# Windowed attention ahead of two expert layers: half-contraction score products, and scale, mask and row maximum in one VectorE instruction

## The chip, the core and the metric

The kernel runs on one core of a Trainium2 chip. A core has five engines that run their own instruction queues and wait for one another by semaphores: TensorE (matrix products into PSUM), VectorE, ScalarE, GpSimd and SyncE, whose queue only issues DMA transfers here. The metric is the device time of one execution in microseconds (us). Lower is better.

## The reference

Three stages follow one another on 2304 tokens (4 batches of 576) with 512 features (8 heads of 64).

```python
scores = scale * np.matmul(q, k.transpose(0, 1, 3, 2))          # scale = 64 ** -0.5
mask_plain = (rel >= 0) & (rel < window)                        # window = 32; heads 0 to 3
mask_dil = (rel >= 0) & (rel < window * dilation) & (rel % dilation == 0)   # heads 4 to 7
scores = np.where(masks[None, :, :, :], scores, -1000000000.0)
scores = scores - np.max(scores, axis=-1, keepdims=True)
attn = np.exp(scores)
attn = attn / (np.sum(attn, axis=-1, keepdims=True) + 1e-09)
x = np.matmul(attn, v)                     # then to tokens x features
# a layer of 8 experts, of which each token takes its best two (gates with noise)
# a gated layer: (silu(x @ w_gate) * (x @ w_val)) @ w_out, 512 to 1536 to 512
```

## The kernel before

The attention stage is cut into 24 tiles (6 of each batch) of 96 queries for all 8 heads. A query sees at most 32 keys, so a tile needs 128 keys; the tokens of the dilated heads are sorted by residue, so that their keys are neighbours too. The two heads of a pair lie in the two halves of the 128 partitions: K of a pair is one 128 x 128 block, and Q is stored twice, each time with the other head's half filled with zeros (memsets at L666 to L668), so that a product over all 128 partitions gives one head's scores. The products are fp32, which TensorE runs as two weight loads and two matmuls each.

Every engine runs the same sequence of steps, `step` for tile t, written out for the first and last tiles and looped in between; the order inside a step is written by hand, and it mixes work of different tiles:

- SyncE (L342 to L368): loads K and both halves of Q of tile t+2 once the scores of t are done, stores 128 zero rows of `ysort` in every second looped step (L348 to L352, 9 stores in all; rows that no expert tile may have written are read later), stores the rows of tile t-3 in three pieces, loads V of t+1. Before the steps it issues the masks, K and Q of tile 0 and the constants (L328 to L341). After the steps it loads the router's logits (L372 to L386).
- TensorE (L408 to L456): for each half s of the heads four score products of tile t (L418 to L421, into a PSUM bank of its own) and four turns of the probabilities of t-1 (L427); then four turns of the output x of t-2 (L435), eight value products of t-1 (L445), the router's logits of t-2 (L454). The logits need the turned x copied to SBUF, and the next step's scores stand behind them.
- VectorE (L634 to L664): for each half, scale and mask in one instruction over 4 x 128 columns (L643) and the row maximum of the four heads (L650); then the normalization of tile t-1 (L655, L657, L661).
- ScalarE (L859 to L887): copies the turned probabilities of t-1 (L866), copies the turned x of t-2 (L881), runs four exponentials of tile t (L874), copies the logits of t-2 (L885, L886), runs the other four exponentials.
- GpSimd (L1029 to L1034) splits the weights of the first two experts during attention.

After attention VectorE works out the routing (L691 to L768), ScalarE waits for the zero stores (L914) ahead of the first expert tile, then 43 expert tiles run, and then six groups of the gated layer.

Of the kernel before, what the change touches and what calls it, by code (L numbers as in the profile page):

```python
# [24 lines left out]
ALU = mybir.AluOpType  # L25
ACT = mybir.ActivationFunctionType
AX = mybir.AxisListType
P = 128
# [5 lines left out]
QT = 96  # L34
# [13 lines left out]
MT = (2 * N + E * (P - 1)) // P  # L48
ROW = 16 + D + 16
# [30 lines left out]
def build(nc, qt, kt, vt, cb, cm, cf, cr, ch, wgn, noise, wexp, wffn, out, xrows, xsort, ysort):  # L80
    ctx = ExitStack()
    with ctx:
# [31 lines left out]
        nmax = sb("nmax", [QT, HEADS])  # L114
        rsum = sb("rsum", [QT, 2, PAIRS])
# [32 lines left out]
        q_sb = [part(HEADS * QT).rearrange("p (s a i) -> p s a i", s=2, a=PAIRS) for _ in range(2)]  # L148
# [71 lines left out]
        q_zero = sem("q_zero")  # L220
# [3 lines left out]
        rowmax = sem("rowmax")  # L224
# [91 lines left out]
        def _(sp):  # L316
# [3 lines left out]
            def load_q(t, u):  # L320
                for s in range(2):
                    rows = slice(HEAD * s, HEAD * (s + 1))
                    sp.dma_start(q_sb[u][rows, s], qt[bass.ds(t, 1), rows].rearrange("o p (a i) -> p (o a) i", a=PAIRS)).then_inc(qk_in[u], 16)
# [3 lines left out]

            sp.dma_start(masks, cm).then_inc(mask_in, 16)  # L328
            load_k(0, 0)
            sp.wait_ge(q_zero, 1)  # L330
            load_q(0, 0)
# [5 lines left out]
            sp.wait_ge(q_zero, 2)  # L337
# [4 lines left out]
            def step(j, u, j3, c):  # L342
# [5 lines left out]
                if not isinstance(t, int) and u == 0:  # L348


                    sp.wait_ge(z_made, 1)
                    sp.dma_start(ysort[bass.ds((j + (MT + 1 - TILES // 2)) * P, P), :], zeros).then_inc(z_out, 16)  # L352
# [33 lines left out]
            load_logits(slice(early_tt, TT))  # L386

# [19 lines left out]
        def _(pe):  # L407
            def step(j, u, j3, c):  # L408
                t = 2 * j + u
                if exists(t):  # L410
                    pe.wait_ge(qk_in[u], 48 * (j + 1))
                if isinstance(t, int) and t == 1:
                    pe.wait_ge(const_in, 32)
                for s in range(2):
                    if exists(t):
                        if after(t):
                            pe.wait_ge(masked, 2 * t - 1 + s)
                        for a in range(PAIRS):  # L418
                            mm = pe.matmul(ps_s[s][0:QT, a * P:(a + 1) * P], q_sb[u][:, s, a, :], k_sb[u][:, a, :],  # L419
                                           start=True, stop=True)  # L420
                        mm.then_inc(scores, 1)  # L421
                    if exists(t - 1):
                        pe.wait_ge(expd, 2 * t - 1 + s)
                        if exists(t - 2):
                            pe.wait_ge(p_copied, 2 * t - 3 + s)
                        for a in range(PAIRS):
                            mm = pe.transpose(ps_pt[:, s, a * QT:(a + 1) * QT], probs[1 - u][:, PAIRS * s + a, :],  # L427
                                              ident[0:QT, 0:QT])
                        mm.then_inc(p_turned, 1)
# [203 lines left out]
        def _(dve):  # L633
            def step(j, u, j3, c):  # L634
                t = 2 * j + u
                if exists(t):
                    for s in range(2):
                        dve.wait_ge(scores, 2 * t + s + 1)
                        if exists(t - 2):
                            dve.wait_ge(p_turned, 2 * t - 3 + s)  # L640
                        pr = probs[u][:, PAIRS * s:PAIRS * (s + 1), :]

                        nc.vector.scalar_tensor_tensor(  # L643
                            out=pr.rearrange("p a k -> p (a k)"), in0=ps_s[s][0:QT, :], scalar=HEAD ** -0.5,
                            in1=masks[:, bass.ds((2 * (j % 3) + u) * PAIRS * P, PAIRS * P)],
                            op0=ALU.mult, op1=ALU.add).then_inc(masked, 1)
                        dve.wait_ge(masked, 2 * t + s + 1)
                        if exists(t - 1):
                            dve.wait_ge(expd, 2 * t - 1 + s)
                        nc.vector.tensor_reduce(nmax[:, PAIRS * s:PAIRS * (s + 1)], pr, AX.X, ALU.max,  # L650
                                                negate=True).then_inc(rowmax, 1)
# [14 lines left out]
            for u in range(2):  # L666
                nc.vector.memset(q_sb[u][HEAD:P, 0], 0.0)
                nc.vector.memset(q_sb[u][0:HEAD, 1], 0.0).then_inc(q_zero, 1)  # L668
# [189 lines left out]
        def _(act):  # L858
            def step(j, u, j3, c):  # L859
# [9 lines left out]
                def exponentials(s):  # L869
                    if exists(t):  # L870
                        act.wait_ge(rowmax, 2 * t + s + 1)
                        for h in range(PAIRS * s, PAIRS * (s + 1)):
                            pr = probs[u][:, h, :]
                            e = nc.scalar.activation(pr, pr, ACT.Exp, bias=nmax[:, h:h + 1])  # L874
                        e.then_inc(expd, 1)

                if exists(t - 2):
                    act.wait_ge(x_turned, t - 1)
                    if exists(t - 3):
                        act.wait_ge(logits, t - 2)  # L880
                    nc.scalar.copy(xT_sb, ps_xt[:, 0:DC * QT].rearrange("p (c i) -> p c i", c=DC)).then_inc(x_copied, 1)  # L881
# [32 lines left out]
            act.wait_ge(z_out, 16 * (TILES // 2 - 3))  # L914
# [81 lines left out]
        def _(pool):  # L996
# [32 lines left out]
            pool.wait_ge(qk_in[0], 48)  # L1029
# [82 lines left out]
def constants():  # L1112
# [8 lines left out]
    for t in range(TPB):  # L1121
        for a in range(PAIRS):
# [3 lines left out]
            masks[:, t, a] = np.where(ok, 0.0, -1e9)  # L1126
# [65 lines left out]
```

## Time and profile before

| | |
|---|---|
| median of 3 runs | 1205.48 us (1201.16 to 1205.67) |
| span of the profiled execution | 1202.9 us |
| time of the profiled execution by itself | not given; its span lies 2.6 us under the median |
| TensorE busy over the span | 1139.0 us (95%) |
| VectorE, ScalarE, GpSimd busy | 412.6, 293.3, 483.7 us |
| mean granted TensorE clock | 0.974 of 2.4 GHz |
| HBM read and written | 94.21 MB and 34.64 MB |

The span goes from the first to the last instruction of one profiled execution. The shares of busy time are means over stages with different limits, so a change in attention has to be read in the rows of attention. Matmuls are pipelined, and the end of one is modelled; distances between starts say more than durations.

### The profile page before, as it was taken

To read this page: it belongs to the slowest core of one execution; us is meant where nothing else is said; L and a number is where in the kernel's file an instruction comes from. 1 tells how busy PE (TensorE), PEld (TensorE's weight loads), DVE (VectorE), ACT (ScalarE), POOL (GpSimd) and SP (SyncE) were. 2 spreads that over 40 slices of the span, in tenths; PEclk is the share of its full clock that TensorE was granted. 3 is DMA by queue.
4 is the path that set the end of the run, shared out by engine and by line. 5 is a ranking of instruction groups with operands and counts; after the bars stand their busy time and mean duration, and the time that the engine had idled before them with its cause. 6 is when DMAs were issued, how large, how long until landed. Compare 5 with 4: busy or idle time off the path is not lost.

```text
span 1202.9 us, 19407 instructions
## 1 busy us (share of the span) xinstructions
PE 1139.0 (95%) x6316; PEld 1002.6 (83%) x6317; DVE 412.6 (34%) x703; ACT 293.3 (24%) x675; POOL 483.7 (40%) x335
## 2 busy tenths in 40 slices
PE   7999439997899999999999998999999999999998
PEld 7999437886688888888888887999999999999997
DVE  6677452222122222222222224342232333323322
ACT  5777401121111111111112112221121121211211
POOL 5883054458483838392967517710010010100000
PEclk9999669999899999999999999999999999999999
DMA  8998338884242424332333322301020020200000
GB/s 251 285 314 274 64 111 280 271 261 131 70 142 81 135 79 126 100 124 94 131 122 121 106 79 77 98 27 53 1 79 0 0 78 0 78 0 0 27 1 27
DMA packets 62637, 129.26 MB, mean 107 GB/s; under 512 B 12784, under 2 KB 20976, under 8 KB 62608
## 3 DMA queue, kind: packets, MB, share of 16 engines
q0 software_dynamic: 18128, 64.42, 18.2%
q1 hardware_dynamic: 32240, 42.17, 10.8%
q10 hardware_dynamic: 12240, 22.29, 5.4%
q8 instruction: 18, 0.29, 0.1%
q14 instruction: 11, 0.09, 0.0%
HBM read 94.21 MB, written 34.64 MB: 107 GB/s over the span
## 4 chain that ended last, share of the span: by engine, by line
PE 80%; DMA 8%; POOL 4%; issue 3%; SPq 2%; DVE 2%; ACT 1%; POOLq 0%; ACTq 0%; DVEq 0%
PE bank L483 11%; PE bank L485 11%; PE bank L484 10%; PE bank L587 4%; PE bank L589 4%; PE bank L588 4%; PE wide L587 4%; PE wide L589 4%; PE wide L588 4%; PE bank L419 3%; PE wide L605 3%; DMA rest<-xrows,ids 3%; PE wide L606 3%; PE wide L607 3%; DMA xsort<-rest 3%
## 5 line engine op out<-in xcount | busy, mean ns | idle before, releaser
L1007 POOL TENSOR_TENSOR wts<-stage,cfs 128x1024 fp32r<-128x1024 f32 x82 | 156.1, 1904 | 129.7 <-PE bank L485 119.6
L1009 POOL TENSOR_TENSOR wts<-stage,wts 128x1024 fp32r<-128x1024 f32 x82 | 196.6, 2398 | 6.4
L483 PE MATMUL bank<-wts,xin 128*128 x344 | 141.7, 412 | 13.7 <-POOL wts L1009 10.5
L779 DVE TENSOR_TENSOR hid<-wide,hid 128x512 fp32r<-128x512 f32 x86 | 59.5, 691 | 266.9 <-ACT hid L911 254.1
L483 PE MATMUL bank<-wts,hid 128*128 x344 | 140.3, 408 | 0.3 <-ACT rest L920 0.3
L911 ACT CAST hid<-wide 128x512 fp32r<-128x512 f32 x86 | 50.5, 587 | 363.7 <-PE wide L534 323.0
L485 PE MATMUL bank<-wts,xin 128*128 x344 | 137.8, 401 | 0.0
L484 PE MATMUL bank<-wts,xin 128*128 x344 | 137.8, 401 | 0.0
L485 PE MATMUL bank<-wts,hid 128*128 x344 | 136.6, 397 | 0.0
L484 PE MATMUL bank<-wts,hid 128*128 x344 | 135.8, 395 | 0.0
L1084 POOL DMA_INDIRECT rest<-ysort,posi x36 | 34.4, 955 | 249.8 <-PE bank L570 240.1
L787 DVE TENSOR_SCALAR rest<-bank 128x512 f32<-128x512 f32 x86 | 59.5, 692 | 140.8 <-PE bank L485 137.0
L587 PE MATMUL bank<-xin,wts 128*128 128x384 f32 x288 | 97.7, 339 | 2.4 <-DVE xin L812 2.4
L587 PE MATMUL wide<-xin,wts 128*128 128x384 f32 x288 | 97.6, 339 | 0.0
L589 PE MATMUL bank<-xin,wts 128*128 128x384 f32 x288 | 97.5, 338 | 0.0
L589 PE MATMUL wide<-xin,wts 128*128 128x384 f32 x288 | 97.5, 338 | 0.0
L588 PE MATMUL wide<-xin,wts 128*128 128x384 f32 x288 | 97.4, 338 | 0.0
L588 PE MATMUL bank<-xin,wts 128*128 128x384 f32 x288 | 97.4, 338 | 0.0
L483 PEld LDWEIGHTS bank<-wts,xin 128*128 128x128 f32 x344 | 65.9, 192 | 28.9 <-issue 14.8
L485 PEld LDWEIGHTS bank<-wts,xin 128*128 128x128 f32 x344 | 65.6, 191 | 16.1
L485 PEld LDWEIGHTS bank<-wts,hid 128*128 128x128 f32 x344 | 64.9, 189 | 15.9
L484 PEld LDWEIGHTS bank<-wts,xin 128*128 128x128 f32 x344 | 66.0, 192 | 14.1
(126 smaller groups left out, 1935.9 us busy)
## 6 DMA issues: line engine op xcount, KB each, us to landing
stage<-wexp POOLq DMA_DIRECT2D x64, 512.0 KB, 4.0
xsort<-rest SPq DMA_DIRECT2D x43, 256.0 KB
ysort<-rest ACTq DMA_DIRECT2D x43, 256.0 KB
rest<-xsort ACTq DMA_DIRECT2D x42, 256.0 KB
stage<-wffn POOLq DMA_DIRECT2D x18, 512.0 KB, 3.8
arena<-vt SPq DMA_DIRECT2D x24, 260.0 KB, 4.1
arena<-kt SPq DMA_DIRECT2D x24, 256.0 KB, 3.8
arena<-qt SPq DMA_DIRECT2D x48, 96.0 KB, 4.3
```

The lines of the kernel that those rows point to most:

```text
L419: mm = pe.matmul(ps_s[s][0:QT, a * P:(a + 1) * P], q_sb[u][:, s, a, :], k_sb[u][:, a, :], start=True, stop=True)
L483: pe.matmul(dst, lhs[:, 0, c, :], w_hi_at, start=first, stop=False)
L484: pe.matmul(dst, lhs[:, 0, c, :], w_lo_at, start=False, stop=False)
L485: return pe.matmul(dst, lhs[:, 1, c, :], w_hi_at, start=False, stop=last)
L587: pe.matmul(dst[:, 0:GN], hi, xin[:, 0, c, :], start=(c == 0), stop=False)
L588: pe.matmul(dst[:, 0:GN], hi, xin[:, 1, c, :], start=False, stop=False)
L589: mm = pe.matmul(dst[:, 0:GN], lo, xin[:, 0, c, :], start=False, stop=(c == DC - 1))
L779: nc.vector.tensor_tensor(hT[:, 1, cs, :], wide[0][:, half, :].rearrange("p (c i) -> p c i", c=4), hT[:, 0, cs, :].bitcast(F32), ALU.subtr ...
L787: nc.vector.tensor_scalar(h_sb[:, 512 * j:512 * (j + 1)], bank[j][:], 0.0, None, ALU.max).then_inc(m_relu, 1)
L911: nc.scalar.copy(hT[:, 0, 4 * half:4 * half + 4, :], wide[0][:, half, :].rearrange("p (c i) -> p c i", c=4)).then_inc(m_hhi, 1)
L1007: nc.gpsimd.tensor_tensor(hi, stage[u][:], cvec(K_ONE, 1).to_broadcast([P, CH]), ALU.mult).then_inc(w_hi, 1)
L1009: nc.gpsimd.tensor_tensor(lo, stage[u][:], hi.bitcast(F32), ALU.subtract).then_inc(w_lo, 1)
```

## The change

The change has five parts.

- Score products go over the 64 partitions of one head only. Q is stored once (the buffers lose the zero halves, and the memsets go), one DMA loads it, and the products of the two heads of a pair are issued in turn, all eight ahead of the turns. They wait for the masking of both halves of the tile before.
- Scale, mask and row maximum of one head are one VectorE instruction over 128 columns. It writes minus the masked, scaled score and, as a second output, the minimum over the row; the masks are scaled to match, and the exponentials take scale -1. A memset of one column precedes each group of four. The semaphore `rowmax` goes; `masked` takes its place.
- The copy of the turned x of tile t-2 moves from ScalarE, where it stood ahead of the first four exponentials, to VectorE, behind the eight new instructions of tile t and ahead of the normalization of t-1.
- K and Q of tile 0 are issued ahead of the masks.
- Zero stores: seven (tiles 36 to 42), after the last loads of logits, in place of nine inside the steps.

```diff
+FULL = 2 * N // P
+        begun = sb("begun", [QT, 2])
-        q_sb = [part(HEADS * QT).rearrange("p (s a i) -> p s a i", s=2, a=PAIRS) for _ in range(2)]
+        q_sb = [part(PAIRS * QT).rearrange("p (a i) -> p a i", a=PAIRS) for _ in range(2)]
...
             def load_q(t, u):
-                for s in range(2):
-                    rows = slice(HEAD * s, HEAD * (s + 1))
-                    sp.dma_start(q_sb[u][rows, s], qt[bass.ds(t, 1), rows].rearrange("o p (a i) -> p (o a) i", a=PAIRS)).then_inc(qk_in[u], 16)
+                sp.dma_start(q_sb[u], qt[bass.ds(t, 1)].rearrange("o p (a i) -> p (o a) i", a=PAIRS)).then_inc(qk_in[u], 16)
...
+            load_k(0, 0)
+            load_q(0, 0)
             sp.dma_start(masks, cm).then_inc(mask_in, 16)
-            load_k(0, 0)
-            sp.wait_ge(q_zero, 1)
-            load_q(0, 0)
...
-                if not isinstance(t, int) and u == 0:
-                    sp.wait_ge(z_made, 1)
-                    sp.dma_start(ysort[bass.ds((j + (MT + 1 - TILES // 2)) * P, P), :], zeros).then_inc(z_out, 16)
...
             load_logits(slice(early_tt, TT))
+            sp.wait_ge(z_made, 1)
+            for i in range(FULL, MT):
+                sp.dma_start(ysort[i * P:(i + 1) * P, :], zeros).then_inc(z_out, 16)
...
+                if exists(t):
+                    if after(t):
+                        pe.wait_ge(masked, 2 * t)
+                    for a in range(PAIRS):
+                        for s in range(2):
+                            rows = slice(HEAD * s, HEAD * (s + 1))
+                            mm = pe.matmul(ps_s[s][0:QT, a * P:(a + 1) * P], q_sb[u][rows, a, :], k_sb[u][rows, a, :],
+                                           start=True, stop=True)
+                            if a == PAIRS - 1:
+                                mm.then_inc(scores, 1)
                 for s in range(2):
-                    if exists(t):
-                        if after(t):
-                            pe.wait_ge(masked, 2 * t - 1 + s)
-                        for a in range(PAIRS):
-                            mm = pe.matmul(ps_s[s][0:QT, a * P:(a + 1) * P], q_sb[u][:, s, a, :], k_sb[u][:, a, :],
-                                           start=True, stop=True)
-                        mm.then_inc(scores, 1)
...
-                        nc.vector.scalar_tensor_tensor(
-                            out=pr.rearrange("p a k -> p (a k)"), in0=ps_s[s][0:QT, :], scalar=HEAD ** -0.5,
-                            in1=masks[:, bass.ds((2 * (j % 3) + u) * PAIRS * P, PAIRS * P)],
-                            op0=ALU.mult, op1=ALU.add).then_inc(masked, 1)
-                        dve.wait_ge(masked, 2 * t + s + 1)
                         if exists(t - 1):
                             dve.wait_ge(expd, 2 * t - 1 + s)
-                        nc.vector.tensor_reduce(nmax[:, PAIRS * s:PAIRS * (s + 1)], pr, AX.X, ALU.max,
-                                                negate=True).then_inc(rowmax, 1)
+                        nc.vector.memset(begun[:, s:s + 1], 0.0)
+                        for a in range(PAIRS):
+                            ins = nc.vector.tensor_tensor_reduce(
+                                out=probs[u][:, PAIRS * s + a, :], in0=ps_s[s][0:QT, a * P:(a + 1) * P],
+                                in1=masks[:, bass.ds((2 * (j % 3) + u) * PAIRS * P + a * P, P)],
+                                scale=-HEAD ** -0.5, scalar=3.0e38, op0=ALU.add, op1=ALU.min,
+                                accum_out=nmax[:, PAIRS * s + a:PAIRS * s + a + 1])
+                        ins.then_inc(masked, 1)
+                if exists(t - 2):
+                    dve.wait_ge(x_turned, t - 1)
+                    if exists(t - 3):
+                        dve.wait_ge(logits, t - 2)
+                    nc.vector.tensor_copy(xT_sb, ps_xt[:, 0:DC * QT].rearrange("p (c i) -> p c i", c=DC)).then_inc(x_copied, 1)
...
-                        act.wait_ge(rowmax, 2 * t + s + 1)
+                        act.wait_ge(masked, 2 * t + s + 1)
...
-                            e = nc.scalar.activation(pr, pr, ACT.Exp, bias=nmax[:, h:h + 1])
+                            e = nc.scalar.activation(pr, pr, ACT.Exp, bias=nmax[:, h:h + 1], scale=-1.0)
...
-                if exists(t - 2):
-                    act.wait_ge(x_turned, t - 1)
-                    if exists(t - 3):
-                        act.wait_ge(logits, t - 2)
-                    nc.scalar.copy(xT_sb, ps_xt[:, 0:DC * QT].rearrange("p (c i) -> p c i", c=DC)).then_inc(x_copied, 1)
...
-            act.wait_ge(z_out, 16 * (TILES // 2 - 3))
+            act.wait_ge(z_out, 16 * (MT - FULL))
...
-            pool.wait_ge(qk_in[0], 48)
+            pool.wait_ge(qk_in[0], 32)
...
-            masks[:, t, a] = np.where(ok, 0.0, -1e9)
+            masks[:, t, a] = np.where(ok, 0.0, -1e9 * HEAD ** 0.5)
```

## Rows read from the trace of the kernel before

**Rows 1.** Busy by stretch: PE, PEld, DVE, ACT, POOL, then clock, DMA share, GB/s.

```profile
60.00:90.00 30.00, 29.69 (x323) 29.59 (x321) 21.43 (x42) 24.10 (x81) 26.72 (x17) 1.00 0.97 314
47.60:51.40 3.80, 3.77 (x21) 3.77 (x22) 1.97 (x3) 0.64 (x2) 3.72 (x2) 0.56 1.00 316
```

**Rows 2.** Chain that ended last, one tile of attention: start us, us, what.

```profile
93.48 0.94 PE bank L419 x8
94.42 0.33 PE wide L427 x4
94.76 0.88 PE bank L419 x8
...
96.29 1.33 PE wide L445 x16
97.63 0.64 PE bank L454 x8
```

**Rows 3.** Timeline: first scores, VectorE's first masking, scores of tile 23.

```profile
7.91 5.44 PE L419 MATMUL bank<-arena 128*96 128x128 f32 x24 [7.91 <-DMA arena<-qt]
...
10.05 0.69 DVE L643 SCALAR_TENSOR_TENSOR arena<-bank,arena 96x512 f32<-96x512 f32 x1 [6.54 <-PE bank L419]
...
122.05 1.09 PE L419 MATMUL bank<-arena 128*96 128x128 f32 x8
```

**Rows 4.** Timeline of SyncE's queue, one step with a zero store.

```profile
110.42 0.37 SPq L318 DMA_DIRECT2D arena<-kt  x1
110.98 1.15 SPq L323 DMA_DIRECT2D arena<-qt  x2
...
115.32 0.37 SPq L318 DMA_DIRECT2D arena<-kt  x1
```

**Rows 5.** Timeline: a wait for Q; a wait of TensorE for ScalarE.

```profile
47.63 1.62 PE L419 MATMUL bank<-arena 128*96 128x128 f32 x8 [1.32 <-DMA arena<-qt]
...
127.15 1.28 ACT L874 ACTIVATE arena<-arena,nmax 96x128 f32<-96x128 f32 x4
...
128.49 0.55 PE L427 MATMUL wide<-cfs,arena 96*128 96x96 f32 x4 [1.13 <-ACT arena L874]
```

**Rows 6.** Groups by line, attention: count, busy us, mean ns, idle before.

```profile
L650 DVE TENSOR_REDUCE nmax<-arena 96x4 f32<-96x512 f32 x48 | 32.8, 682 | 4.0 <-DVE arena L643 1.1
L643 DVE SCALAR_TENSOR_TENSOR arena<-bank,arena 96x512 f32<-96x512 f32 x48 | 32.7, 682 | 14.0 <-PE bank L419 13.8
...
L655 DVE TENSOR_SCALAR rsum<-wide 96x8 f32<-96x8 f32 x24 | 3.9, 161 | 10.1 <-PE wide L445 10.1
...
L419 PE MATMUL bank<-arena 128*96 128x128 f32 x384 | 54.9, 291 | 9.6 <-DMA arena<-qt 9.5
```

**Rows 7.** Timeline of TensorE, VectorE and ScalarE inside steady tiles.

```profile
98.12 1.09 PE L419 MATMUL bank<-arena 128*96 128x128 f32 x8
...
98.44 1.28 ACT L874 ACTIVATE arena<-arena,nmax 96x128 f32<-96x128 f32 x4
...
99.05 0.49 PE L427 MATMUL wide<-cfs,arena 96*128 96x96 f32 x4
...
99.33 0.69 DVE L643 SCALAR_TENSOR_TENSOR arena<-bank,arena 96x512 f32<-96x512 f32 x1 [0.55 <-PE bank L419]
...
100.14 0.68 DVE L650 TENSOR_REDUCE nmax<-arena 96x4 f32<-96x512 f32 x1
...
100.75 0.68 DVE L643 SCALAR_TENSOR_TENSOR arena<-bank,arena 96x512 f32<-96x512 f32 x1
...
102.45 0.16 DVE L655 TENSOR_SCALAR rsum<-wide 96x8 f32<-96x8 f32 x1 [0.31 <-PE wide L445]
...
102.89 0.69 DVE L661 TENSOR_TENSOR arena<-wide,rinv 96x512 f32<-96x512 f32 x1
```

**Rows 8.** Timeline of VectorE in routing: two short instructions without a wait between.

```profile
166.89 0.14 DVE L763 TENSOR_SCALAR done_need<-cum 1x1 int32<-1x1 f32 x1
166.96 0.15 DVE L766 TENSOR_SCALAR small<-small 128x18 f32<-128x18 f32 x1
```

More of the change, by code:

```diff
@@ L219, in build @@
         v_in = [sem(f"v_in{i}") for i in range(2)]
-        q_zero = sem("q_zero")
         z_made = sem("z_made")
@@ L223, in build @@
         scores = sem("scores")
-        rowmax = sem("rowmax")
         masked = sem("masked")
@@ L336, in _ @@
             load_k(1, 1)
-            sp.wait_ge(q_zero, 2)
             load_q(1, 1)
@@ L410, in step @@
                 if exists(t):
-                    pe.wait_ge(qk_in[u], 48 * (j + 1))
+                    pe.wait_ge(qk_in[u], 32 * (j + 1))
                 if isinstance(t, int) and t == 1:
                     pe.wait_ge(const_in, 32)
-                for s in range(2):
-                    if exists(t):
-                        if after(t):
-                            pe.wait_ge(masked, 2 * t - 1 + s)
-                        for a in range(PAIRS):
-                            mm = pe.matmul(ps_s[s][0:QT, a * P:(a + 1) * P], q_sb[u][:, s, a, :], k_sb[u][:, a, :],
-                                           start=True, stop=True)
-                        mm.then_inc(scores, 1)
+                if exists(t):
[8 more added lines that the diff above has]
+                                mm.then_inc(scores, 1)
+                for s in range(2):
                     if exists(t - 1):
@@ L640, in step @@
                             dve.wait_ge(p_turned, 2 * t - 3 + s)
-                        pr = probs[u][:, PAIRS * s:PAIRS * (s + 1), :]
-                        nc.vector.scalar_tensor_tensor(
-                            out=pr.rearrange("p a k -> p (a k)"), in0=ps_s[s][0:QT, :], scalar=HEAD ** -0.5,
-                            in1=masks[:, bass.ds((2 * (j % 3) + u) * PAIRS * P, PAIRS * P)],
-                            op0=ALU.mult, op1=ALU.add).then_inc(masked, 1)
-                        dve.wait_ge(masked, 2 * t + s + 1)
                         if exists(t - 1):
                             dve.wait_ge(expd, 2 * t - 1 + s)
-                        nc.vector.tensor_reduce(nmax[:, PAIRS * s:PAIRS * (s + 1)], pr, AX.X, ALU.max,
-                                                negate=True).then_inc(rowmax, 1)
+                        nc.vector.memset(begun[:, s:s + 1], 0.0)
[11 more added lines that the diff above has]
+                    nc.vector.tensor_copy(xT_sb, ps_xt[:, 0:DC * QT].rearrange("p (c i) -> p c i", c=DC)).then_inc(x_copied, 1)
                 if exists(t - 1):
@@ L664, in step @@
                         ALU.mult).then_inc(normed, 1)
-            for u in range(2):
-                nc.vector.memset(q_sb[u][HEAD:P, 0], 0.0)
-                nc.vector.memset(q_sb[u][0:HEAD, 1], 0.0).then_inc(q_zero, 1)
             nc.vector.memset(zeros, 0.0).then_inc(z_made, 1)
```

## The prediction

> **What bounds the kernel now.** I read the busy table by stretch first, then the chain of waits, then the groups by line, then the order of time of single steps. The change touches only the attention stage at the start of the span; routing, experts and the gated layer follow it on one chain, so what attention gains or loses should reach the end whole.
>
> In the middle of attention TensorE is busy 29.69 of 30 us and VectorE 21.43 [rows 1]. The chain of waits says the same: there it runs through TensorE alone, 4.78 us a tile [rows 2]: score products 0.94 + 0.88, three groups of four turns at 0.33 (one stands), value products 1.33, logits 0.64. So one tile costs what TensorE's queue costs, and VectorE's work is hidden. From the first score product (7.91) to those of tile 23 (122.05) lie 23 tiles and 114.14 us [rows 3], against 23 x 4.78 = 109.9; the rest is stalls. Several of these are SyncE's doing: it needs 4.90 us from one K load to the next where a zero store lies between [rows 4], more than a tile, so Q loads come late; the longest such stall idled TensorE 1.32 us [rows 5], and after it the granted clock was 0.56 over 3.8 us, mostly the lower level of 1.2 GHz [rows 1].
>
> **The change, part by part.** All is worked out per tile, and then over 23 tiles.
>
> *Score products.* 16 pairs of weight load and matmul (an fp32 product is two) now take 1.82 us [rows 2]. After the change the two heads of a pair lie in different halves of the array's rows and are issued in turn. The trace holds no such products. Without overlap they cost 1.82 as now, with full overlap half, 0.91. I take 1.28: the logits' pairs, whose streams are short, still come 80 ns apart (0.64 / 8) [rows 2], so 80 ns is what a load and a matmul need at the least in this stage, and 16 x 80 = 1.28.
>
> By the Trainium skill, TensorEngine Tiling, Key Properties, a change of tiling mode drains the array. No row shows such a switch; a score matmul lasts 291 ns by the profile [rows 6] and comes 117 apart, so my estimate of a drain is 0.17 us, and with one ahead of the scores the tile below would be 5.19 instead of 5.02 and the time 1209. The sum goes on without it.
>
> *Scale, mask, maximum.* Now two instructions of 682 and two of 682 ns on VectorE [rows 6]. In their place come eight of 128 elements, each with a second output, and two one-column fills. By 161 ns for 8 and 682 for 512 elements [rows 6, 7] one of 128 lasts 285 ns. An instruction that waits for nothing starts 0.61 us after one of 0.68 [rows 7], 0.07 earlier than its end, so 0.21 is the lower end. Two tiny instructions without a wait start 0.07 apart [rows 8]; if writing the minimum is one such step and nothing overlaps, 0.285 + 0.07 = 0.36 is the upper end. I take 0.28, the middle, and 0.07 for a fill: 8 x 0.28 + 0.14 = 2.38 us.
>
> *Copy of turned x.* It goes from ScalarE to VectorE, 384 elements: 0.55 us by the same line. What matters is its place. On VectorE it stands behind the eight reductions of tile t; TensorE's logits of tile t-2 wait for it, and the score products of t+1 are queued behind these logits. So a ring closes that isn't there now: scores (1.28), VectorE's start 0.28 after them (transposes begin at 99.05, VectorE at 99.33 [rows 7]) but two loads and matmuls earlier, since the first heads' last product is the last but one (-0.16), reductions 2.38, copy 0.55, 0.05 until TensorE goes on (ScalarE's end at 128.43, TensorE at 128.49 [rows 5]), logits 0.64. Together **5.02 us**. TensorE's own work is 1.28 + 0.99 + 1.33 + 0.64 = 4.24, so it idles 0.78 in each tile. VectorE's normalization, 1.13 us from its first to its last instruction [rows 7], comes after the copy and ends before the next scores: it waits for value products that are done by then, and fits in the logits and scores. ScalarE's ring is shorter: 0.32 from the logits' end to the second four exponentials (98.12, 98.44), 1.28 for these [rows 7], 0.05, then 0.33 + 0.33 + 1.33 + 0.64 on TensorE: 4.28. It is the floor should VectorE be fast. ScalarE's removed copy is hidden work now and gives nothing.
>
> *Waits that are added or moved.* The scores of t+1 now wait for all eight reductions of t; these end before the copy, for which the logits ahead of the scores wait anyway, so this wait costs nothing as long as the ring holds. VectorE's copy waits for the turns of t-2 (long done) and for the logits of t-3; behind it on VectorE stands the normalization of t-1, for which nobody is late. ScalarE's exponentials wait for the reductions instead of the separate maximum.
>
> *SyncE and the transfers.* Each tile issues one Q load instead of two (1.15 us for both [rows 4], so 0.58 less), and the nine zero stores of 256 KB leave the loop. Its step falls to 4.3 us or less, under the 5.02 of the ring, and DMA engines busy 0.97 of the time [rows 1] lose 2.36 MB. So the stalls inside the 114.14 should go; the next thing late is VectorE's copy, which is already in the ring. The seven zero stores come behind the last logits loads; ScalarE waits for them before the first expert tile. I cost them at nothing: the routing on VectorE hides them. With no cover, 1.84 MB at 314 GB/s [rows 1] are 5.8 us.
>
> *Start.* K and Q now go ahead of the masks (96 x 3072 numbers of 2 bytes, 0.59 MB: 1.9 us at 314 GB/s [rows 1]) and wait for no fill, so the first product, at 7.91, starts about 2.5 us earlier. But VectorE now starts 2.14 us after it (10.05) [rows 3], for half of the heads; with both halves interleaved on a cold clock it may need up to twice that, and it needs the masks; GpSimd's first two weight loads, which wait for Q, move up with it and share the rate. So between 0.4 and 2.5 us are gained; I take 1.5, the middle.
>
> *Sum.* 23 x 5.02 = 115.5 against 114.1: +1.3. Start -1.5. Tail of three steps and zero stores: 0, with 1.5 to either side. In all -0.2 us on a span of 1202.9. The runs' median lies 2.6 above this span (no own time of the profiled execution is given), which I leave as it is: 1205.5 - 0.2 = **1205.3 us**. What TensorE gains it spends waiting for VectorE.
>
> **Rivals.** A change of 6 us (0.5%) is what a measurement of this kernel can tell from none; in the sum that is 0.26 us a tile.
>
> *Full overlap (faster).* Scores cost 0.91. The ring is 0.91 - 0.11 + 0.28 + 2.38 + 0.55 + 0.05 + 0.64 = 4.70: 23 x 4.70 = 108.1, so -6.0 - 1.5 = -7.5: 1198. With reductions at 0.21 as well the ring falls to 4.14, under ScalarE's 4.28, which then binds: -15.7 - 1.5, 1188. For it: loads for one half of the rows need not wait for streams in the other. Against it: the 80 ns of the logits' pairs, that hold whatever is streamed. The Trainium skill, TensorEngine Tiling, Theoretical Speedup, gives up to 2x for a contraction of 64 or less, which is this rival; no run here shows it.
>
> *No overlap (slower).* TensorE runs the halves one after the other, as it runs all fp32 pairs in the trace now, 117 ns apart. Its place is the same ring: 1.82 - 0.23 + 0.28 + 2.38 + 0.55 + 0.05 + 0.64 = 5.49, 23 x 5.49 = 126.3: +12.2 - 1.5, 1216. It decides from score products of about 1.6 us on, where the ring passes 5.3. For it: half a contraction streams as many columns. Against it: the issue in turn, into two banks, leaves nothing that orders the two halves.
>
> *The clock (slower).* TensorE would idle 0.78 us in every tile. After 1.32 us of idleness the clock fell [rows 1, 5]; in the middle of attention, with 0.31 us idle in 30, it was 1.00 [rows 1]. In between no row speaks. Held at the lower level, scores and logits double: the ring is 2.56 - 0.32 + 0.28 + 2.38 + 0.55 + 0.05 + 1.28 = 6.78, 1246 us.
>
> **How the numbers follow.** Forecast 0.35; full overlap 0.28; no overlap 0.27; clock 0.10. The forecast's own range comes from the reductions: 0.21 gives a ring of 4.46 (1192), 0.36 gives 5.66 (1220). Of its 0.35, 0.09 are faster, 0.16 the same, 0.10 slower; of full overlap 0.20 faster and 0.08 same; of no overlap 0.01, 0.04 and 0.22; the clock is all slower. Sum: faster 0.30, same 0.28, slower 0.42. No overlap with reductions at 0.36 would give 6.13, 1231. The range 1191 to 1229 leaves out the clock (0.10) and about 0.04 at either end.
>
> **What would show it.** Right: the chain of waits in attention alternates between TensorE's scores and logits and VectorE's reductions and copy, tiles about 5.0 us apart; logits idle before they start, for VectorE's copy; no wait for Q loads in the middle; the eight reductions of a tile in some 2.3 us. Wrong: logits that start without idleness (then VectorE isn't the ring), score products of a tile in about 0.9 or 1.8 us, reductions over 0.36 or under 0.21 apart, a granted clock below 0.9 in mid-attention. A zero store or logits load that delays routing would break the cost of nothing.

## The result and the profile after

The changed kernel takes 1191.65 us (median of 4 runs, 1190.89 to 1194.67) against 1205.49 (1201.16 to 1205.67): a ratio of 0.9889, 95% interval 0.986 to 0.9919. It is faster by 1.1%, 13.8 us. The forecast of 1205.3 was "no change"; the time lies at the low edge of its range, among the faster cases, to which 0.30 was given. The profiled execution is the slowest of the four, 1194.67 with a span of 1193.0, so the two profiles differ by 9.9 us only.

Some words stand for the same things throughout: the products are the score products of a tile, the turns are the transposes of its probabilities (eight in a tile) and of its output x (four), a tile's length is the distance from its products to those of the next, and a ring is a closed chain of waits that gives one tile its least length.

Busy time in the middle of attention, columns as in [rows 1]:

```profile
60.00:90.00 30.00, 29.64 (x349) 27.09 (x348) 21.99 (x143) 23.37 (x80) 26.40 (x18) 1.00 0.94 297
```

TensorE is as busy as before, and the granted clock is 1.00 of 2.4 GHz. The chain that ended last, one tile (the answer to [rows 2]):

```profile
65.28 1.05 PE bank L414 x16
66.33 0.48 PE wide L424 x4
66.81 0.05 issue
66.86 0.55 PE wide L424 x4
67.41 0.33 PE bank L432 x4
67.74 1.35 PE wide L442 x16
69.09 0.68 PE bank L451 x8
```

A tile takes 4.49 us in place of 4.78. The eight score products (L414, 16 pairs of load and matmul) take 1.05 in place of 1.82; 0.48 of that comes back as small waits, most of all around the turns of the probabilities (L424: 0.48 + 0.05 + 0.55 for two groups that took 0.33 each). Where these come from stands in the order of time (the answer to [rows 7]; the first number is the start, the second the time from the group's first start to its last end):

```profile
87.77 1.12 PE L414 MATMUL bank<-arena 64*96 64x128 f32 x16
...
88.01 1.28 ACT L872 ACTIVATE arena<-arena,nmax 96x128 f32<-96x128 f32 x4
...
89.12 0.06 DVE L640 MEMSET begun<- 96x1 f32 x1 [0.70 <-PE bank L414]
89.16 0.29 DVE L642 CUSTOM_DVE_ANT_0 arena<-bank,arena 96x128 f32<-96x128 f32 x1
89.38 0.08 DVE L642 DVE_READ_ACCUMULATOR2_ANT nmax<- 96x1 f32 x1
...
89.48 1.07 ACT L864 COPY arena<-wide 128x384 f32<-128x384 f32 x2 [0.19 <-PE wide L424]
...
90.07 1.43 PEld L442 LDWEIGHTS wide<-arena 128*96 128x96 f32 x16
...
90.66 0.28 DVE L642 CUSTOM_DVE_ANT_0 arena<-bank,arena 96x128 f32<-96x128 f32 x1
...
90.87 0.55 DVE L652 COPY arena<-bank 128x384 f32<-128x384 f32 x1
...
91.48 0.84 PE L451 MATMUL bank<-wgate,arena 128*96 128x16 f32 x8
...
92.25 0.90 PEld L414 LDWEIGHTS bank<-arena 64*96 64x96 f32 x16
```

VectorE's ring is there: it starts 1.35 us after the products, needs 1.75 for eight fused instructions 0.21 apart (the row minimum is written by an instruction of its own, 0.08, beside the next one) and 0.55 for the copy; 0.06 later the logits begin, and 0.77 later the next products. That is 4.48. Close behind it stands work of ScalarE: its second exponentials (88.01) end at 89.29 and release the second turns, and its first copy of turned probabilities (89.48 for 0.48) releases the value products, whose loads start at 90.07. From there to the logits it is 1.40; in the runs below in which VectorE's copy is out of the way it is 1.35. So VectorE holds the logits up by some 0.05 us, too little to show as idle time: the value products end, by their modelled end, at 91.64, after the logits' start. Start of the stage and its last tile (the answer to [rows 3]):

```profile
4.17 2.02 PE L414 MATMUL bank<-arena 64*96 64x128 f32 x16 [4.17 <-DMA arena<-qt]
...
12.68 2.02 PE L414 MATMUL bank<-arena 64*96 64x128 f32 x16 [6.47 <-DMA arena<-qt]
...
18.91 2.03 PE L414 MATMUL bank<-arena 64*96 64x128 f32 x16
...
24.57 1.12 PE L414 MATMUL bank<-arena 64*96 64x128 f32 x16
...
114.68 1.12 PE L414 MATMUL bank<-arena 64*96 64x128 f32 x16
```

Before, the scores of the fourth tile:

```profile
21.51 1.09 PE L419 MATMUL bank<-arena 128*96 128x128 f32 x8
```

The first products come 3.7 us sooner, but TensorE then waits 6.47 us for the second Q, and the first three tiles run at the lower level (the 16 pairs in 2.02, later in 1.12). The scores of the fourth tile start at 24.57; before, at 21.51. From there to tile 23 it is 90.11 us; before, 100.54 (21.51 to 122.05). The balance of the profiles is: start +3.1, these 20 tiles -10.4, from there to the first expert tile -0.2 (46.7 before, 46.5 after), the rest -2.3, together -9.9. Of the 10.4, 5.8 are 20 x (4.78 - 4.49); 4.6 are stalls that are gone. The rest after attention isn't touched by the change; in the fourteen profiles of this study it lies between 1026 and 1034 us (span less the start of the first expert tile), so the 2.3 is within what single executions differ by.

The zero stores, in the chain of the same execution:

```profile
131.73 2.55 DMA arena<-xrows
134.40 0.32 DVE arena L693
```

The last logits load lands in 2.55 us with seven stores issued right behind it, and routing goes on at 134.40; no wait for the stores shows in the chain, and from the scores of tile 23 to the first expert tile it takes as long as before.

### The profile page after: what moved, and what is told of

It is laid out like the page before. It is cut to its first block, busy times and chain, and to the rows that moved or that the text cites. A ratio compares the mean times of both kernels' runs of the same rounds, so it can differ in the third digit from the quotient of the medians.

```text
span 1193.0 us, 19678 instructions
## 1 busy us (share of the span) xinstructions
PE 1127.4 (95%) x6316; PEld 986.7 (83%) x6317; DVE 401.9 (34%) x1059; ACT 284.9 (24%) x651; POOL 483.6 (41%) x335
## 4 chain that ended last, share of the span: by engine, by line
PE 83%; DMA 8%; POOL 4%; issue 2%; DVE 1%; ACT 1%; SPq 0%; POOLq 0%; ACTq 0%; DVEq 0%
PE bank L480 11%; PE bank L481 11%; PE bank L482 11%; PE bank L584 4%; PE bank L585 4%; PE bank L586 4%; PE wide L585 4%; PE wide L584 4%; PE wide L586 4%; DMA xsort<-rest 4%; DMA rest<-xrows,ids 4%; PE wide L602 3%; PE wide L442 3%; PE wide L604 3%; PE wide L603 3%; PE wide L531 2%
## 5 line engine op out<-in xcount | busy, mean ns | idle before, releaser
L481 PEld LDWEIGHTS bank<-wts,xin 128*128 128x128 f32 x344 | 66.1, 192 | 13.8
```

Of the source, the lines that this page charges most:

```text
L481: pe.matmul(dst, lhs[:, 0, c, :], w_lo_at, start=False, stop=False)
```

## Experiments

Each is compared with the kernel before on the same chip, so the ratios can be set beside one another and the times of different runs only roughly; a trace is of one execution. The diffs are against the kernel after unless said otherwise, and "..." stands for lines left out or for arguments.

**Products alone.** The kernel before with only the half products in turn (and the single Q load that they need); masks, maxima, copy and zero stores as before.

```diff
-                            pe.wait_ge(masked, 2 * t - 1 + s)
...
+                        pe.wait_ge(masked, 2 * t)
+                    for a in range(PAIRS):
+                        for s in range(2):
...
-                            mm = pe.matmul(..., q_sb[u][:, s, a, :], k_sb[u][:, a, :],
...
+                            mm = pe.matmul(..., q_sb[u][rows, a, :], k_sb[u][rows, a, :],
```

> The kernel before with the half-contraction products alone (Q stored and loaded once, products in turn); masks, maximum, copy on ScalarE, zero stores and the order of the first loads as before. Theory: the gain is the products' and needs no new VectorE instruction, because VectorE's old work (two times 1.3 us a tile, no copy) fits beside 4.5 us; the tile falls from 5.03 (stalls included) to about 4.55 us and the time to about 1195. Rival: without the fused instruction VectorE becomes the bound and the time stays at 1203 to 1206 us.

Measured: 1192.83 us, ratio 0.9914 (0.9885 to 0.9943). The products of two tiles in its chain:

```profile
67.40 1.05 PE bank L415 x16
...
71.85 1.05 PE bank L415 x16
```

The tile is 4.44, scores in 1.05. Scores of the fourth tile at 22.96, of tile 23 at 112.02: 89.06 = 20 x 4.45, without stalls, though a zero store still stands in every second step of SyncE; such a step now takes 4.45 from one K load to the next (73.11, 77.56), no more than the tile. So the products bring what the whole change brings, as far as the times can tell, and the single Q load is enough against the stalls; moving the zero stores adds nothing that can be seen. The order of the first loads is the old one here: the second products wait 2.26 us, by the profile for VectorE and not for Q, and the fourth tile's scores come 1.6 us sooner than after.

**Full contraction.** The other four parts without the first: Q with zero halves again, products over 128 partitions, in the same order.

```diff
...
-                            mm = pe.matmul(..., q_sb[u][rows, a, :], k_sb[u][rows, a, :],
+                            mm = pe.matmul(..., q_sb[u][:, s, a, :], k_sb[u][:, a, :],
...
```

> The change, but with Q stored twice with zero halves and products over all 128 partitions, issued in the same order. Theory: the products of the two halves of the array overlap in the change and here can't, so a tile's 16 pairs take 1.8 to 1.9 us instead of 1.05; VectorE's ring (scores, eight reductions, copy, logits) then sets the tile at about 5.2 us instead of 4.48, and the time is about 1206 us. Rival: the products are shorter for another reason (order of issue, one wait in place of two); then the tile stays near 4.5 us and the time near 1192.

Measured: 1204.39 us, ratio 1.0005 (0.9989 to 1.0022): no change. One tile of its chain:

```profile
72.48 1.82 PE bank L418 x16
74.29 0.66 PE wide L428 x8
74.95 0.33 PE bank L436 x4
...
75.36 1.54 PE wide L446 x16
76.90 0.64 PE bank L455 x8
```

The products take what they took before, 1.82, and the tile 5.06. So the gain needs the half contraction: the same order, into the same two banks, brings nothing without it. How much of it is the order is seen in the runs with blocks below. The tile is not set by VectorE as expected: the chain stays on TensorE, and the value products wait for ScalarE's copy.

**The two wide instructions back**, with the copy left on VectorE.

```diff
...
-                            ins = nc.vector.tensor_tensor_reduce(...)
...
+                        nc.vector.scalar_tensor_tensor(...)
...
+                        nc.vector.tensor_reduce(nmax[:, PAIRS * s:PAIRS * (s + 1)], pr, AX.X, ALU.max, ...)
```

> The kernel after with the masks and the row maxima taken by the two wide VectorE instructions of before again, and the copy of the turned x left on VectorE, behind them. Theory: the fused instruction brought nothing by itself, because with the copy on ScalarE VectorE had room (products alone: 1192.8); with the copy on VectorE it is what makes room. VectorE's ring from products to logits is then 1.27 (products to the first wide instruction, in the run of the products alone) + 2.73 (four instructions at 0.68, 68.57 to 71.30 there) + 0.55 copy + 0.05 + 0.77 logits and the step to the next products = 5.37 us per tile against 4.49: 23 tiles, +20 us, about 1212. TensorE idle ahead of the logits by 0.9 us per tile. Rival: the copy has a tile's slack and the rings of after were no bound: 4.5 per tile, 1191.

Measured: 1212.07 us, ratio 1.0076 (1.0049 to 1.0104), the tile 5.34 in most steps, 5.49 and 5.78 in single ones (expected 5.37). In order of time:

```profile
76.76 0.68 DVE L648 TENSOR_REDUCE nmax<-arena 96x4 f32<-96x512 f32 x1
77.36 0.54 DVE L654 COPY arena<-bank 128x384 f32<-128x384 f32 x1
...
77.96 0.16 PEld L452 LDWEIGHTS bank<-wgate,arena 128*96 128x96 f32 x1 [0.82 <-DVE arena L654]
```

Here the forecast's ring binds: VectorE's last maximum, its copy, and TensorE idle for it ahead of the logits. Copy and fused instruction have to be read as a pair: with the copy on VectorE the fused instruction saves some 20 us (ratio 1.0076 to 0.9889); with the copy on ScalarE it wasn't needed (products alone: 0.9914). Together they bring nothing that the times can tell.

**Products in blocks.** The same half products, four of the first heads ahead of four of the second.

```diff
-                    for a in range(PAIRS):
-                        for s in range(2):
+                    for s in range(2):
+                        for a in range(PAIRS):
...
```

> The change, but the four products of the first heads are issued ahead of the four of the second, not in turn. Theory: two products overlap only where neighbours in the queue lie in different halves of the array; in blocks only one pair of neighbours does, the products take about 1.8 us, TensorE's own work is about 5.0 us a tile, and the time is about 1202 us. Rival: half a contraction is faster by itself; then the products still take about 1.0 us and the time stays near 1191.

Measured: 1286.44 us, ratio 1.0684 (1.0647 to 1.0721). A clear miss. One tile of its chain:

```profile
71.62 2.92 PE bank L414 x16
74.54 1.47 PE wide L424 x8
76.01 0.64 PE bank L432 x4
76.65 2.51 PE wide L442 x16
```

Everything takes about twice its time, the turns of x and the value products too, which the edit doesn't touch: 0.64 for 0.33, 2.51 for 1.33. TensorE runs at the lower level of 1.2 GHz throughout attention, busy 30.00 of 30 us. The expert products take 411 ns on average, as after (412): there the clock is up. All four runs lie between 1282.83 and 1288.44. Two things came together, the order and the clock, and the next run parts them.

**Blocks after the start.** In turn for the first four tiles, in blocks from the fifth.

```diff
-                    for a in range(PAIRS):
-                        for s in range(2):
+                    order = [(a, s) for a in range(PAIRS) for s in range(2)]
+                    if not isinstance(t, int) or t > 3:
+                        order.sort(key=lambda x: x[1])
...
+                        for a, s in order:
```

> The kernel after with the score products in turn (one of each half) for the first four tiles, and four of one half ahead of four of the other from the fifth. It parts the two things that came together when all tiles had the blocks (1286 us: 2.92 us for 16, everything at half rate until 260 us). Theory: the low clock came from never having risen in the start; here the records show the rise at 20 to 22 us as in after, ahead of the blocks, and it stays up: products at half of 2.92, that is 1.46, tile 4.49 + 0.41 = 4.9, about 1201. Rival: the blocks themselves hold the clock down, wherever they stand: the tiles go back to 8.7 us soon after the fifth, about 1275 to 1286.

Measured: 1200.3 us, ratio 0.9971 (0.9943 to 0.9999), over runs from 1193.41 to 1207.59. One tile:

```profile
71.97 1.56 PE bank L417 x16
73.53 0.81 PE wide L427 x8
...
74.75 1.54 PE wide L445 x16
76.29 0.64 PE bank L454 x8
```

The clock stays up; the blocks cost 0.51 us a tile by themselves (1.56 for 1.05), the tile is 4.96. So of the 0.77 that the half products save, the issue in turn brings 0.51; the other 0.26 (1.82 to 1.56) comes in blocks too. The order is worth some 9 us in the tiles (20 of 0.47), and some 85 more where blocks from the first tile keep the clock from rising. Why they do that no run tells.

**Copy between the groups**: VectorE copies x after the first four reductions, to shorten its ring alone.

```diff
+                reductions(0)
                 if exists(t - 2):
                     dve.wait_ge(x_turned, t - 1)
...
+                reductions(1)
```

> The change, but the copy of turned x stands on VectorE between the two groups of four reductions and not behind the second. Theory: two rings of equal length (4.48 us) set the tile, ScalarE's (logits, copies of logits, second four exponentials, turns, value products, logits) and VectorE's (scores, reductions, copy, logits); this edit shortens VectorE's alone by 0.9 us, so the time stays at 1190 to 1192 us. Rival: the copy behind the reductions alone sets the tile; then it falls to about 4.25 us and the time to about 1187.

Measured: 1191.17 us, ratio 0.9877 (0.9841 to 0.9912). The products of two tiles in its chain:

```profile
63.89 1.05 PE bank L414 x16
...
68.34 1.05 PE bank L414 x16
```

The tile is 4.44, 0.04 less than after: a gain of 0.9 us in 20 tiles, too little for the times. In its profile that is lost at the start, where full rate comes only at 30.6 us.

**Exponentials first**: ScalarE's second exponentials ahead of its two logits copies, to shorten its ring alone.

```diff
                 exponentials(0)
+                exponentials(1)
                 if exists(t - 2):
                     act.wait_ge(logits, t - 1)
...
-                exponentials(1)
```

> The change, but ScalarE runs the second four exponentials ahead of its wait for the logits and their copies. Theory of two equal rings: this shortens ScalarE's ring alone, VectorE's stays at 4.48 us, so the time stays at 1190 to 1192 us. Rival: ScalarE's wait for the logits alone sets the tile; then it falls to about 4.25 us and the time to about 1187.

Measured: 1189.71 us, ratio 0.9876 (0.9835 to 0.9917). The products of two tiles in its chain:

```profile
65.50 1.05 PE bank L414 x16
...
69.98 1.05 PE bank L414 x16
```

The tile stays at 4.48.

**Both.**

> Both edits together: copy between the groups, exponentials ahead of the logits' copies. Theory of two equal rings: both are shortened, TensorE's own queue (products 1.05, turns 1.0 and 0.33, value products 1.35, logits 0.68) sets the tile at 4.2 to 4.3 us, and the time falls to about 1187 us. Rival: TensorE's own queue with its drains sets the 4.48 us already; then nothing changes, 1191 us.

Measured: 1186.09 us, ratio 0.9851 (0.9819 to 0.9884). One tile:

```profile
73.37 1.05 PE bank L414 x16
74.42 0.81 PE wide L424 x8
75.23 0.33 PE bank L432 x4
...
75.63 1.54 PE wide L442 x16
77.17 0.64 PE bank L451 x8
```

The times tell neither of the two edits from the kernel after, and the interval of both together overlaps that of the kernel after too. The tiles, which repeat within 0.02 us over most of each trace, tell more, and they speak against the theory of two rings of equal length: the copy between the groups alone gives 4.44, the exponentials first alone 4.48, both 4.44. So VectorE's ring alone set the 4.48, and shortening ScalarE's second exponentials changes no tile. Behind it stands, at 4.44, another ring, where 4.2 to 4.3 was expected: products, turns, ScalarE's first copy of the turned probabilities, value products, logits. In this run the eight turns go without a break, and TensorE waits between the turns of x and the value products (0.57 from start to start where 0.33 is the work) for that copy (from 70.56 for 0.48, the value products from 71.19). The same 0.11 lies between the copy's end and the loads for the value products after, with either edit alone, and with the products alone. The time came out as expected for another reason, most of it behind the last tile's products: from the scores of tile 23 to its logits it is 9.7 us here, 9.5 with the exponentials first alone, and 12.3 after, where the granted clock is 0.50 from 121.2 us on, ahead of the last value products and logits (here it is still 1.00 up to 124.0). So the exponentials first show behind the last tile, and not in the tiles.

**Weights later**: GpSimd's first two loads of 512 KB wait for the second Q.

```diff
-            pool.wait_ge(qk_in[0], 32)
+            pool.wait_ge(qk_in[1], 32)
```

> The change, but GpSimd's first two weight loads wait for Q of tile 1 and not of tile 0. Theory: in the change these loads (1 MB) start 3.7 us earlier than before and share the rate with K and Q of tile 1, so that TensorE waits 6.5 us for tile 1; with the loads behind Q of tile 1 its products start at about 8.5 us instead of 12.7, and about 3 us of the time go: 1188 to 1189 us. Rival: tile 1 is late because masks, constants and V lie ahead of it in SyncE's queue; then its products move by 1 us or less and the time stays at 1191.

Measured: 1189.36 us, ratio 0.9877 (0.9838 to 0.9915), no difference to the kernel after that the times can tell. In the trace the second scores start at 10.91 in place of 12.68, the fourth at 22.74 in place of 24.57: 1.8 us, less than half of what the theory wanted. These are single executions: in the seven profiles whose first loads are those of after, the second scores start between 10.98 and 12.77, so part of the 1.8 can be spread. 4.78 us of the wait for the second Q stay; the masks and constants are issued ahead of it, which is the rival's reason.

**Both rings and weights later.**

> Both ring edits and GpSimd's first weight loads behind Q of tile 1. If the two gains add, about 1184 us; if the transfers bind once the tile is shorter (DMA engines were busy 0.9 of the time in mid-attention), 1187 us or more.

Measured: 1185.21 us, ratio 0.9846 (0.9799 to 0.9893), which can't be told from both rings alone (0.9851). Second scores at 9.75, fourth at 21.91; the tile stays 4.44, so the transfers don't bind.

**Products of zeros at the start**, on top of that: 28 products whose result nothing reads.

```diff
+                if isinstance(t, int) and t == 0:
+                    pe.wait_ge(z_made, 1)
+                if isinstance(t, int) and t < 2:
+                    for _ in range(12 + 4 * t):
+                        pe.matmul(ps_l[0:QT, 0:P], zeros[:, 0:QT], zeros[:, 0:P], start=True, stop=True)
```

> The best kernel so far (copy between the two groups of reductions, exponentials ahead of the logits copies, GpSimd's first weights after the second Q: 1185.2) with 28 products of zeros, whose result nothing reads: 12 ahead of the first scores, 16 between the scores of the first and of the second tile, while TensorE waits for the second Q there. Theory: the second and third tile take 6.24 and 5.92 us because TensorE runs at half rate until 19.6 us; the products of zeros bring the rise ahead, the second and third tile take 4.6 each, scores of the fourth at 18.9 in place of 21.9, time about 1182.5. Rival: the rise comes no sooner, or the waits for loads take up what is won: scores of the fourth at 21.5 to 22, 1185.

Measured: 1182.78 us, ratio 0.9833 (0.9807 to 0.9858); the interval of the kernel without them overlaps it, so the gain shows in the trace only. Start of its chain (L408 are the zeros, two instructions to a product; L419 the scores):

```profile
1.65 5.43 PE bank L408 x24
7.08 1.42 PE bank L419 x16
8.49 3.67 PE bank L408 x32
12.16 1.05 PE bank L419 x16
...
15.89 1.05 PE bank L419 x16
...
20.26 1.05 PE bank L419 x16
```

The products of zeros take 226 ns a pair ahead of the first scores and 115 behind them: the clock rises during these scores, and the second and third tile take 3.73 and 4.37 us in place of 6.24 and 5.92. They are too many: the first scores come 2.8 us later than without, the second 2.3. Of the 3 us expected at the fourth tile, 1.7 came (20.26 for 21.98 in the chain without).

**Second Q ahead** of the constants, the gate and V, on top of that.

```diff
+            load_k(1, 1)
+            load_q(1, 1)
             sp.dma_start(cfs[:], cf).then_inc(const_in, 16)
...
-            load_k(1, 1)
-            load_q(1, 1)
```

> The same as the kernel with the products of zeros, and the second tile's K and Q issued on SyncE's queue ahead of the constants, the gate and V. Theory: the second scores wait 3.5 us for the second Q, which is issued at 4.68 behind those; issued at 2.8 it lands about 1.9 us sooner, scores of the second tile at about 8 in place of 9.75, everything after by 1.5 to 2 sooner, 1181. Rival: it lands no sooner since the same bytes share the queues, or the constants for the turns come later by as much: the second tile ends where it did, 1182.5 or what the kernel with the products of zeros gives.

Measured: 1181.94 us, ratio 0.9826 (0.98 to 0.9851). Second scores at 11.72 (12.09 without, not the 9.75 that the expectation starts from), of the fourth tile at 19.82 (20.19), of tile 23 at 108.91 (108.99). The zeros' 3.66 us stand ahead of the second scores, so the run doesn't show when the second Q landed: inconclusive on its question, and no different in time. This or the kernel before it is the fastest of all, 22 us under the kernel before the change on the same chip.

## Why the prediction was right and wrong

**What bounds: right.** Attention alone moved, and the gain reached the end. TensorE's queue was the chain, and most of the stalls (4.6 of some 4.9 in 20 tiles) are gone with one Q load, even with the zero stores left in the steps, as the sum had it; in the run with full contraction they are gone with two Q loads and no zero stores, at tiles of 5.06. In the profile before, TensorE waits 1.6 us for loads of Q and 0.5 for loads of V between 25 and 123 us, and the step behind the longest such wait takes 6.46 at the lower clock.

**Score products: the step that failed.** The sum took 1.28 by "80 ns is what a load and a matmul need at the least in this stage". They take 1.05, 66 ns a pair. The 80 ns of the logits hold for pairs on the same rows, one after another (they are 0.64 for 8 still); half products in turn come closer, and in blocks they take 98 (1.56 for 16). The rival with 0.91 was nearer than the sum (0.14 off against 0.23), though its full overlap didn't come. By the Trainium skill, TensorEngine Tiling (Array Packing), Theoretical Speedup, a contraction of 64 or less gives up to 2 times. The traces stay inside that: 1.82 / 1.05 is 1.7, and 1.82 / 1.56 in blocks 1.2.

The Trainium skill (TensorEngine Tiling (Array Packing), Key Properties) says that a change of tiling mode drains the array. If that is what lengthens the steps beside the half products, it costs less than the 0.17 that was estimated for the switch ahead of them: from the logits to the products it is 0.73 from start to start with half products (72.57, 73.30 in the run with both rings) and 0.65 with full ones, from the turns to those of x 0.72 and 0.66. That is 0.08 and 0.06.

**Reductions: mis-sized, inside their bounds.** 0.28 was taken, the middle; 0.21 was the lower end, from two wide instructions, and it is the value: 1.75 for all in place of 2.38.

**The ring: right in kind, too long.** 5.02 was forecast, 4.48 measured: products -0.23, reductions -0.63, and +0.32 against it: VectorE begins 0.30 after the products make way for the turns and not 0.12 (the -0.16 for the last but one didn't come), and the step from the logits to the products is 0.13 longer. The copy is 0.55 as said. That this ring binds is shown twice: with the wide instructions the tile is 5.34 and TensorE idles for it, and with VectorE's copy between the groups the tile falls from 4.48 to 4.44. ScalarE's floor, put at 4.28 by way of the second exponentials, is 4.44, and the wait that sets it is another: the value products wait for the first copy of the turned probabilities, which the sum left out. So the forecast's own case "reductions at 0.21", a ring of 4.46 and 1192, had the mechanism and nearly the size, and the rival's 1188, in which ScalarE binds at 4.28, had not. That it also meets the time is in part luck. Inside the ring -0.23 and +0.32 nearly cancel. On the span it meant 1202.9 - 13.1 = 1189.8; the scores of the fourth tile came 4.8 later than by it (+3.1 for 3 x 4.46 - 13.6 - 1.5 = -1.7), the 20 tiles took 0.9 more (90.11 for 20 x 4.46 = 89.2), and -0.2 and -2.3 behind them make 1193.0, which is what the profile has. The late start is hidden by 2.3 us in which single executions differ, and by a profile that is the slowest of its four.

**What would show it.** Two marks of the wrong case appeared or nearly did: logits that start without visible idleness, and reductions at 0.21, where "under 0.21" was the mark. The first one misleads. VectorE's ring was the longest all the same, by 0.04 us, and idle time read from modelled ends doesn't show so little; the starts do (1.40 against 1.35 from the value products to the logits). The clock was 1.00 in the middle, as the sum had it, and the durations agree; the rival on the clock fell.

**Start: wrong sign.** -1.5 was taken; the first scores came 3.7 sooner, but the fourth 3.1 later. That GpSimd's loads move up and share the rate was said and priced at the first tile only; the second Q pays: it makes TensorE wait 6.47 us. With the loads behind the second Q again the fourth scores stood 1.8 sooner in single executions. The clock is the other part: before, full rate is reached with the products at 13.78 us; after, between the turns at 20.87 and those of x at 22.18. The run with the products alone has the old order of loads, and its second products wait for VectorE and not for Q; its fourth scores stand at 22.96, 1.45 later than before, with full rate between the turns at 19.61 and those of x at 20.35. So about half of the 3.1 comes along with the half products, and the other half, 1.6, with the new order. The products of zeros bring the full rate ahead to the first scores, and the second and third tile are then 4.1 us shorter together.

**Zero stores at nothing: right**, as the chain above shows.

**Sum and range.** Products and reductions were both taken well inside their bounds, and both came out in the low part; the start lay outside its bounds, on the wrong side, and gave a third of it back. The range took in the case of fast reductions, and so just held the time: 1191.65 against its end at 1191.

## What to carry to other kernels

Most of what half contractions bring here needs the products of the two halves issued in turn (1.05 us, 1.56 in blocks, 1.82 without); look at the order first. When a change lengthens one engine's part of a ring and shortens another's, price the parts as pairs and work out the ring of every engine, with every copy in it: here the next ring stood 0.04 us behind the longest, so that a repair of the longest could bring no more. A load that starts sooner can take the rate from the one that is needed next (the wait of 6.47 us for the second Q).

## What the runs showed of the hardware

- An order of products decided whether the clock rose: in blocks from the first tile, TensorE shows no wait from the second tile's products (11.96 us) on and stayed at half rate through attention; in blocks from the fifth tile, when it was up, it stayed up.
- When the clock rises can differ by 8 us between two kernels with the same first loads: the kernel after and the one with the copy between the groups have their second products within 0.1 us of each other, and full rate comes at some 22 us in one and 30.6 in the other.
- The granted-clock column says 1.00 for 60 to 90 us of the run in blocks throughout, where every group takes twice its time. The level has to be read from durations there.
- The second output of the fused VectorE instruction (0.08 us) costs nothing in the row of eight: they start 0.21 apart while each lasts 0.28.
